# Four weight rests on TensorE, half of the early moves on a second queue, one scan moved ahead

## The diff under test

Four rests of w_in (slices 0 to 3) are computed on TensorE: the identity times the staged slice, in exact fp32, plus a minus-identity times its `hi` part, in fp32r, summed in an `up` bank, which ScalarE then reads into `win_lo`. These four stand in the place of four of the five groups of filler matmuls. For chunks 0 and 1, two of the four moves of `y` are issued from GpSimd's queue. The scan of chunk 2's keys goes ahead of chunk 1's masks on VectorE, x_lo of chunk 0 ahead of chunk 2's masks, x_lo of chunk 1 right behind rest 4, and the orders of ScalarE's early work and the waits follow. Lines of the diff that are empty are left out.

```diff
@@ -29,6 +29,8 @@
 TILE = 4 * P
 WARM_UP = 14
 LAG = 3
+PE_RESTS = 4
 HSLOT, GSLOT, STAGES = 2, 4, 7
 WCH = 8
 MPC = MT // WCH
@@ -141,6 +143,13 @@
                  Room(banks, banks[:2], bank_t[:, front], kk[:, :], qq[:, 0, :]))
         rooms = [Room(banks, (bank_t, up_ps[1]), up_ps[0][:, front], kk[:, :], qq[:, i, :]) for i in range(2)]
+        minus = g_lo[:, GSLOT - 1, 0:P]
+        def rest_bank(m):
+            return up_ps[m % 2][:, 0:KD * P].rearrange("p (k f) -> p k f", k=KD)
         def room_of(s):
             return early[s] if s < EARLY else rooms[s % 2]
@@ -162,12 +171,16 @@
         mid_loaded = [sem(f"mid_loaded{i}") for i in range(2)]
         mid_stored, out_stored = sem("mid_stored"), sem("out_stored")
         y_moved = [sem(f"y_moved{i}") for i in range(2)]
+        half_moved = [sem(f"half_moved{i}") for i in range(2)]
         const_set, blank_set, ones_set = sem("const_set"), sem("blank_set"), sem("ones_set")
         up_done, down_done, acc_done, res_ready = sem("up_done"), sem("down_done"), sem("acc_done"), sem("res_ready")
         h_ready, squared, ghi_ready, glo_ready = sem("h_ready"), sem("squared"), sem("ghi_ready"), sem("glo_ready")
         whi_ready = [sem("win_hi_ready"), sem("wout_hi_ready")]
         wlo_ready = [sem("win_lo_ready"), sem("wout_lo_ready")]
+        rest_done, rest_ready = sem("rest_done"), sem("rest_ready")
         g_scanned, total_ready, inv_ready, f_scanned = (
             sem("g_scanned"), sem("total_ready"), sem("inv_ready"), sem("f_scanned"))
         kk_ready, qq_ready = sem("kk_ready"), sem("qq_ready")
@@ -191,6 +204,17 @@
             return s // 2 + 1
+        def wait_rests(eng, i, slices):
+            if i == 0:
+                eng.wait_ge(rest_ready, min(slices, PE_RESTS))
+                slices -= PE_RESTS
+            wait(eng, wlo_ready[i], slices)
+        def moved(s):
+            return ((s // 2 + 1) * MOVES - MOVES // 2) * Q if s >= 0 else 0
         def width(it):
             n = it // MT
             return (FIRST[n] if n < N1 else SECOND[n - N1]) * P
@@ -235,7 +259,8 @@
                 wait(sp, xlo_ready, s - 1)
                 for odd in range(2):
                     sp.wait_ge(y_ready[odd], s + 1)
-                for half in range(2):
+                for half in range(1 if s < 2 else 2):
                     rows = slice(half * HP, half * HP + HD)
                     sp.dma_start(x_new[half * HD:(half + 1) * HD, s % 2, :, :],
                                  y[rows, s % 2, 0:KD * P]).then_inc(y_moved[s % 2], Q)
@@ -261,7 +286,7 @@
                 j = use * WCH + c
                 if j >= STAGES:
                     of, oc = divmod(j - STAGES, WCH)
-                    sp.wait_ge(wlo_ready[of % 2], of // 2 * MT + (oc + 1) * MPC)
+                    wait_rests(sp, of % 2, of // 2 * MT + (oc + 1) * MPC)
                 if use % 2 == 0:
                     w = (w1_in, w2_in)[use // 2]
                     src = w[:, c * MPC * P:(c + 1) * MPC * P].rearrange("(k p) f -> p k f", p=P)
@@ -438,8 +463,11 @@
                     pe.wait_ge(y_ready[1], s + 1)
                 if (s := chunk_at(it - 2, VALUES)) is not None:
                     pe.wait_ge(state_ready, s + 1)
+                if it == 0:
+                    pe.wait_ge(rest_ready, PE_RESTS)
                 if n in (0, N1):
-                    pe.wait_ge(wlo_ready[0], n // N1 * MT + m + 1)
+                    wait_rests(pe, 0, n // N1 * MT + m + 1)
                 bank, w, cols = up_ps[m % 2][:, 0:width(it)], slice(m * P, (m + 1) * P), x_cols(n)
                 for c in range(KD):
                     pe.matmul(bank, win_hi[:, c, w], x_hi[:, c, cols], start=(c == 0), stop=False)
@@ -450,7 +478,7 @@
             def down(it):
                 n, m = divmod(it, MT)
                 if n in (0, N1):
-                    pe.wait_ge(wlo_ready[1], n // N1 * MT + m + 1)
+                    wait_rests(pe, 1, n // N1 * MT + m + 1)
                 pe.wait_ge(glo_ready, it + 1)
                 wide = slice(0, width(it))
                 gh, gl = g_hi[:, it % GSLOT, wide], g_lo[:, it % GSLOT, wide]
@@ -468,22 +496,34 @@
             def idle(times):
                 for _ in range(times):
                     pe.matmul(up_ps[1][:, 0:P], ident[:, :], ident[:, :], start=True, stop=True)
+            def rest(m):
+                pe.wait_ge(whi_ready[0], m + 1)
+                wait(pe, rest_ready, m - 1)
+                src, hi, _ = w_slices(0, m)
+                pe.matmul(rest_bank(m), ident[:, :], src, start=True, stop=False)
+                pe.matmul(rest_bank(m), minus, hi, start=False, stop=True).then_inc(rest_done, 1)
             pe.wait_ge(ones_set, 1)
             for _ in range(WARM_UP):
                 pe.matmul(up_ps[1][:, 0:P], score[:, 0, 0, :], score[:, 0, 0, :], start=True, stop=True)
-            pe.wait_ge(const_set, 3)
+            pe.wait_ge(const_set, 4)
             for s in range(EARLY):
                 att_scores(s)
                 att_keys(s)
-                idle(4)
+                if s == 0:
+                    idle(4)
+                else:
+                    rest(2 * s - 1)
                 att_values(s)
                 att_state(s)
                 if s < EARLY - 1:
-                    idle((4, 7)[s])
+                    rest(2 * s)
             for it in range(LAST):
                 n, m = divmod(it, MT)
                 if m == 0 and n < N1:
@@ -523,11 +563,13 @@
             def att_y(s, odd):
                 act.wait_ge(y_done[odd], s + 1)
                 wait(act, kk_stored, (s - TURN + 1) * Q)
-                wait(act, y_moved[s % 2], s // 2 * MOVES * Q)
+                wait(act, y_moved[s % 2], moved(s - 2))
                 act.activation(y_pairs(s, odd), room_of(s).y[odd][0:HP + HD, :, :], ACT.Copy).then_inc(y_ready[odd], 1)
             def att_x(s):
-                act.wait_ge(y_moved[s % 2], (s // 2 + 1) * MOVES * Q)
+                act.wait_ge(y_moved[s % 2], moved(s))
+                if s < 2:
+                    act.wait_ge(half_moved[s], MOVES // 2 * Q)
                 wait(act, up_done, tiles_to_ring(s) * MT)
                 act.activation(x_hi[:, :, s % RING * P:(s % RING + 1) * P], x_new[:, s % 2, :, :],
                                ACT.Copy).then_inc(xhi_ready, 1)
@@ -565,21 +607,31 @@
                         act.wait_ge(acc_done, c + 1)
                     act.activation(res[:, c, wide], acc_ps[c][:, wide], ACT.Copy).then_inc(res_ready, 1)
+            def read_rest(m):
+                act.wait_ge(rest_done, m + 1)
+                act.activation(win_lo[:, :, m * P:(m + 1) * P], rest_bank(m), ACT.Copy).then_inc(rest_ready, 1)
             act.preload_act_table_set("mish")
             act.wait_ge(const_set, 3)
             att_kk_tok(0)
+            split_weights(0, 0)
+            split_weights(0, 1)
             att_y(0, 0)
             att_y(0, 1)
-            for m in range(4):
-                split_weights(0, m)
+            split_weights(0, 2)
+            read_rest(0)
+            split_weights(0, 3)
             att_kk_tok(1)
+            read_rest(1)
             att_y(1, 0)
             att_y(1, 1)
             att_x(0)
+            read_rest(2)
+            split_weights(0, 4)
             att_kk_tok(2)
-            for m in range(4, 6):
-                split_weights(0, m)
             att_x(1)
+            read_rest(3)
+            split_weights(0, 5)
             att_y(2, 0)
             att_y(2, 1)
             for m in range(6, 8):
@@ -648,7 +700,7 @@
             def att_turn(s):
                 dve.wait_ge(kk_ready, s + 1)
-                dve.wait_ge(y_moved[s % 2], s // 2 * MOVES * Q)
+                dve.wait_ge(y_moved[s % 2], moved(s - 2))
                 dve.transpose(y[:, s % 2, :], room_of(s).kk_flat).then_inc(kk_turned, 1)
             def att_keep(s):
@@ -678,7 +730,7 @@
             def att_y(s):
                 dve.wait_ge(y_done[1], s + 1)
                 wait(dve, kk_stored, (s - TURN + 1) * Q)
-                wait(dve, y_moved[s % 2], s // 2 * MOVES * Q)
+                wait(dve, y_moved[s % 2], moved(s - 2))
                 dve.tensor_copy(y_pairs(s, 1), room_of(s).y[1][0:HP + HD, :, :]).then_inc(y_ready[1], 1)
             def att_x(s):
@@ -726,20 +778,20 @@
             att_scale(1)
             att_state(0)
             att_keep(1)
+            att_scan(2)
             att_mask(1)
-            att_scan(2)
             att_decay(2)
             att_scale(2)
             att_state(1)
             att_keep(2)
+            att_x(0)
             att_mask(2)
-            att_x(0)
-            for m in range(4):
-                split_weights(0, m)
+            split_weights(0, 4)
             att_x(1)
+            split_weights(0, 5)
             att_state(2)
-            for m in range(4, 8):
-                split_weights(0, m)
+            split_weights(0, 6)
+            split_weights(0, 7)
             for it in range(LAST):
```

(13 more changed lines are left out.)

## What the kernel has to compute

```python
# q, k, v, alpha: (4, 8, 768, 48); w_in (384, 2048), w_out (2048, 384), twice
for t in range(S):
    state = alpha[:, :, t, :, None] * state + einsum('bhd,bhe->bhde', k[:, :, t], v[:, :, t])
    y[:, :, t] = einsum('bhd,bhde->bhe', q[:, :, t], state)
x = y.transpose(0, 2, 1, 3).reshape(3072, 384)
h = x @ w_in
g = h * tanh(log1p(exp(h)))
x = g @ w_out
return maximum(x @ w2_in, 0) ** 2 @ w2_out
```

## The kernel as it stood

| what | value |
|---|---|
| median time | 886.09 us |
| the profiled execution's own time | 886.12 us |
| its span | 884.4 us |
| TensorE busy (PE) | 877.2 us, 99% |
| VectorE busy (DVE) | 402.6 us, 46% |
| ScalarE busy (ACT) | 284.8 us, 32% |
| granted TensorE clock | 1.00 throughout |
| first 24.6 us: PE, DVE, ACT busy | 21.50, 19.42, 9.26 us |
| `kk` scan L623, 128x512 | 1.22 us |
| chunk 2's first score matmul starts | 19.31 us |
| first `up` matmul starts | 24.67 us |

### One profiled run, no edit

How to read it: one execution, slowest core, us unless ns; L and a number is a source line. 1 busy time by engine, 2 the same in 40 slices (tenths; PEclk the granted TensorE clock), 3 DMA queues, 4 the chain that set the end, 5 groups by cost and what they waited for, 6 DMA issues and landing times.

```text
span 884.4 us, 13404 instructions
## 1 busy us (share of the span) xinstructions
PE 877.2 (99%) x5306; PEld 738.2 (83%) x5306; DVE 402.6 (46%) x710; ACT 284.8 (32%) x575; POOL 2.0 (0%) x11
## 2 busy tenths in 40 slices
PE   8999999999999999999999999999999999999998
PEld 8899988888888888888888888888888888888886
DVE  7987674444555444431242454343242343333232
ACT  3643232223223222322433434332322322322332
POOL 0000000000000000000000000000000000000000
PEclk9999999999999999999999999999999999999999
DMA  7966645323333431214411300200200200000000
GB/s 228 301 178 168 154 105 142 83 78 115 84 86 98 146 91 42 78 26 130 143 37 53 107 1 1 72 0 1 72 1 1 71 1 1 37 0 1 36 1 36
DMA packets 79438, 66.47 MB, mean 75 GB/s; under 512 B 46480, under 2 KB 65168, under 8 KB 79376
## 3 DMA queue, kind: packets, MB, share of 16 engines
q1 hardware_dynamic: 79376, 65.62, 25.2%
HBM read 46.20 MB, written 14.68 MB: 69 GB/s over the span
## 4 chain that ended last, share of the span: by engine, by line
PE 97%; DVE 1%; DMA 1%; issue 0%; SPq 0%; ACT 0%; DVEq 0%
PE acc_ps L463 45%; PE up_ps L445 15%; PE up_ps L446 15%; PE up_ps L447 15%; PE bank_a L376 3%; PE bank_t L410 1%; PE bank_t L403 1%; PE up_ps L410 1%; PE up_ps L426 1%; PE up_ps L473 1%; DMA att_in<-alpha 0%; DVE win_lo L715 0%; DVE kk L623 0%; DMA x_new<-y 0%; PE bank_b L376 0%
## 5 line engine op out<-in xcount | busy, mean ns | idle before, releaser
L463 PE MATMUL acc_ps<-g_hi,wout_hi 128*128 128x512 f32 (+1 forms) x624 | 235.2, 377 | 0.6 <-DVE wout_lo L715 0.5
L445 PE MATMUL up_ps<-x_hi,win_hi 128*128 128x512 f32 (+1 forms) x624 | 232.8, 373 | 0.7 <-DVE x_lo L687 0.7
L463 PE MATMUL acc_ps<-g_hi,wout_lo 128*128 128x512 f32 (+1 forms) x624 | 232.7, 373 | 0.0
L463 PE MATMUL acc_ps<-g_lo,wout_hi 128*128 128x512 f32 (+1 forms) x624 | 232.6, 373 | 0.0
L446 PE MATMUL up_ps<-x_lo,win_hi 128*128 128x512 f32 (+1 forms) x624 | 232.6, 373 | 0.0
L447 PE MATMUL up_ps<-x_hi,win_lo 128*128 128x512 f32 (+1 forms) x624 | 232.5, 373 | 0.0
L693 DVE TENSOR_TENSOR h<-h 128x512 f32<-128x512 f32 x96 | 66.4, 692 | 243.4 <-ACT h L547 243.4
L699 DVE TENSOR_TENSOR g_lo<-h,g_hi 128x512 fp32r<-128x512 f32 (+1 forms) x208 | 133.2, 642 | 89.8 <-ACT g_hi L542 89.7
L540 ACT ACTIVATE h<-up_ps 128x512 f32<-128x512 f32 (+1 forms) x112 | 60.1, 536 | 272.2 <-PE up_ps L447 266.8
L547 ACT ACTIVATE h<-up_ps 128x512 f32<-128x512 f32 x96 | 57.4, 598 | 262.9 <-PE up_ps L447 262.9
L463 PEld LDWEIGHTS acc_ps<-g_hi,wout_hi 128*128 128x128 f32 x624 | 117.4, 188 | 22.5 <-DVE wout_lo L715 1.0
(11 more groups left out here) (87 smaller groups left out, 485.6 us busy)
## 6 DMA issues: line engine op xcount, KB each, us to landing
att_in<-alpha SPq DMA_DIRECT2D x24, 258.5 KB, 3.3
att_in<-k SPq DMA_DIRECT2D x24, 256.0 KB, 4.2
att_in<-q SPq DMA_DIRECT2D x24, 256.0 KB, 4.3
stage<-w_in SPq DMA_DIRECT2D x16, 384.0 KB, 5.1
stage<-w_out SPq DMA_DIRECT2D x16, 384.0 KB, 3.3
turned_dram<-y SPq DMA_DIRECT2D x20, 256.0 KB, 4.3
kk_tok<-turned_dram SPq DMA_DIRECT2D x80, 64.0 KB, 2.8
att_in<-v SPq DMA_DIRECT2D x24, 192.0 KB, 2.9
```

Of the source, the lines that this page charges most:

```text
L445: pe.matmul(bank, win_hi[:, c, w], x_hi[:, c, cols], start=(c == 0), stop=False)
L463: last = pe.matmul(acc_ps[c][:, wide], a, b, start=(m == 0 and i == 0), stop=(m == MT - 1 and i == 2))
```

## Timing with the edit

About level: a run takes 0.16% less time than it did.

The kernel after takes 884.77 us (median of 20 runs, 884.35 to 885.54) against 886.20 us (885.94 to 886.47) for the kernel before: a ratio of 0.9984, 95% interval 0.9977 to 0.9991. That is 1.4 us less. Its profiled execution took 884.75 us with a span of 883.0 us, against 884.4 before.

What follows compares the result with a forecast made beforehand. TensorE was taken to set the end from its first `up` matmul: 886.09 less 1.3 us of earlier start and 0.2 us of later idles gives 884.6 us, range 883.7 to 885.9.

Steps and rivals of the forecast that it cites:

- TensorE sets the end: From its first `up` matmul at 24.67 us TensorE was said to idle only 0.88 us in the next 35.4 us.
- VectorE's four rests hold x_lo of chunk 1: On VectorE before `up`: four w_in rests take 1.96 us ahead of x_lo of chunk 1; removing them ends TensorE's 0.73 us wait.
- TensorE's own chunk 2 would be the next bound: Before `up`: chunk 2's scores start near 18.8 instead of 19.31, its TensorE work ends near 23.4, 1.3 us earlier.
- x of chunk 1 would have slack with two queues: At chunk 1's moves: last SyncE issue 0.7 us earlier though y comes 0.6 us later; the read has until about 22.8.
- Rests done earlier free stage slots earlier: Behind the first `up`: earlier free stage slots may give back 0.2 to 0.5 us of TensorE's later idles.
- The other side, GpSimd's moves several microseconds late: GpSimd's half of chunk 1 lands near 24.5 instead of 22.4, `up` starts at 25.6, time 887.0 us; no separate chance given.

## Afterwards

### Why the prediction was right

The forecast was 884.6 us, and the median is 884.77. The mechanism of the earlier start was right. That the sum came out within 0.2 us is luck in part: the start was taken 0.3 us too large and the waits behind it 0.3 us too small, and the two errors cancelled.

**TensorE sets the end, and the change is worth what it moves its start and takes from its waits: right.** In eight kernels the span less the start of the first `up` and less TensorE's waits behind it is 858.9 to 859.1 us.

**VectorE's four rests hold x_lo of chunk 1, for which TensorE waits 0.73 us: right.** Where the rests were put back on VectorE and the other two parts of the change kept, the wait was back with 0.74 us and the kernel took 885.97 us against 886.20 before.

**TensorE's own chunk 2 would be the next bound, 1.3 us earlier with the scan's help: the bound was right, the size was not.** The start came 0.97 us earlier. The scan ahead of chunk 1's masks was to bring chunk 2's scores from 19.31 to 18.8; they came at 19.14. The queries were there earlier (ready at 18.4), but the same scan had made chunk 1's masks 0.6 us later, and with them TensorE's values of chunk 1. Behind these stood a rest on TensorE, which took 1.02 us and not the 0.9 estimated. Most of the miss was in the prediction's own sum: in the kernel before, TensorE's fillers behind chunk 1's state began at 17.52, and with the 0.65 us that the prediction allowed for the later masks and its 0.9 us for a rest the scores come at 19.07, not 18.8:

```profile
17.52 1.83 PE L473 MATMUL up_ps<-ident 128*128 128x128 f32 x14
19.31 0.37 PE L376 MATMUL bank_a<-qq,kk 48*128 48x128 f32 x1
```

With the scan back in its old place the start was only 0.18 us later and the time 884.60 us, no worse.

**x of chunk 1 would have slack with two queues: right, and more than said.** With all moves back on SyncE the start did not change at all. What the prediction missed is that this kernel was 0.7 us slower all the same, at 885.47 us. A move costs SyncE's queue about 0.6 us of issuing, and two fewer let it issue the next w_in loads at 19.57 instead of 20.59. They also bring chunk 1's rows to ScalarE earlier; behind x_hi ScalarE reads the last of the four rests, which frees the slot for w_out, so that its first load goes out at 22.34 instead of 22.80. With both late, TensorE waited 0.97 us for w_out at its first `down`; how that divides between the two was not tested. "DMA: Bandwidth & Descriptors" in the Trainium skill, section "Issuing engines are not separate DMA queues", says that issuing on several engines saves only the time on the issuing sequencer. The trace agrees: chunk 1's large move landed 2.0 us after its issue from GpSimd and 2.1 us from SyncE, so what the second queue gave was earlier issues. Here that small time was worth 0.7 us.

**Rests done earlier free stage slots earlier, "which may give back 0.2 to 0.5 us": the term that was far too small.** It stood in the sum with 0.2 us, the low end of its range; the wait that went is 0.52 us. And it is no extra beside the start: what the start is worth depends on it. With SyncE's two w_out loads held about as long as before (the first went out at 24.16 instead of 22.34, and with it everything behind it in SyncE's order) and nothing else changed, TensorE still started at 23.66, yet the kernel took 886.06 us against 884.77. The kernel before with only x_lo of chunk 1 ahead of three rests on VectorE started just as early, at 23.74, and took 886.82 us, slower than before (ratio 1.0009, interval 1.0001 to 1.0018). In both, TensorE ran early into data that was no earlier: it waited 1.30 and 1.32 us for the first rest of w_out behind the scan of chunk 3. That rest began at 33.77 and 34.35, against 33.80 before. The second kernel is slower than before because its new order also made rests 1 to 3, the slots and so this rest later.

**The main cause, outright:** the change gains 1.4 us because the four rests are off VectorE and are read out of TensorE's banks by 22.3 us, where VectorE had them done at 24.2. With them out of the way of x_lo of chunk 1 TensorE starts 0.97 us earlier, and the early rests free stage slots, so that SyncE's loads of w_out and its moves of chunk 2 go out 1.8 and 2.4 us earlier. About 1.3 of the 1.4 us hang on the second (886.06 against 884.77 us with the loads held). Neither part does it alone: an early start alone gained nothing, and early slots alone could have gained 0.5 us at most, an estimate from the 0.76 us that TensorE waited behind its start before and the 0.24 us that are left; they were not tried alone. The second queue serves the same end, with 0.7 us; the moved scan adds nothing that the times show. x_lo of chunk 0 ahead of chunk 2's masks and ScalarE's new order came with the change too, and neither was undone alone.

**The other side, GpSimd's moves several microseconds late, did not come:** they land about 2 us after their issue, and x_hi of chunk 1 is written at 21.42, 1.0 us earlier than before.

What stays open is how the held loads' 1.3 us divide between the w_out slices and chunk 2's moves behind them. A hold on these moves alone was meant to tell; it made the last of them only 0.24 us later, and the kernel took 884.80 us. Its trace has a wait of 0.33 us behind the scan of chunk 3 that the kernel after has not, for chunk 3's alpha, whose load stands right behind the moves in SyncE's order. In the kernel with the loads held the trace puts 0.27 us of waiting on the w_out slice itself (TensorE's first `down`, 28.50) and 1.30 us on the chain from chunk 2's moves; that this division is the true one is read from releasers and was not tested.

### What to carry to other kernels

A start that is moved forward is worth only as much as the next in-order queues can follow: look for the wait that the earlier start would run into, and follow it back to what issues its data, before counting the gain. Here a work list on SyncE gated by slots tied the engines together: the early start gave nothing while the loads into these slots went out as late as before (886.06 us against 886.20), and the change gave 1.4 us once they went out sooner. An issue taken off a busy queue is worth looking at the same way: what stands behind it in that queue, and what the data that it brings will let go on. When one engine finishes a job early by a reordering, check on the next in-order engine whether something else was pushed back by as much: the scan gained 0.8 us on VectorE and 0.17 on TensorE.

### What the runs showed of the hardware that was not expected

An issue on SyncE's queue is not of constant length. The first move of chunk 2 took 1.46 us to issue at 23.93 in the kernel after, and 0.52 us when it was held until 25.10, so that the next one began at 25.43 and at 25.68: a hold of 1.2 us cost 0.25. The DMA engines' mean busy share was 0.96 from 23 to 25 us in the first case, and 0.66 from 25 to 27 us in the second. What makes an issue long, no run here settles.

A rest of 384 columns on TensorE, exact fp32 product and fp32r product together, took 1.02 us from its first matmul to the next work, against 0.47 us of VectorE's time from one rest to the next instruction (21.56 to 22.03). In this kernel it stands where fillers stood.
